# Sums of log-decays on TensorE from two rounded float32r parts in place of one float32 operand

## The diff under test

`around` and `behind` become float32r. The logs `la` are copied by ScalarE into a rounded part `la_high`; VectorE subtracts it from `la` into a rounded part `la_low`. Each sum becomes two float32r products into the same bank, one for each part. The sums in spans (L312) go on reading `la` itself. Two masks of the setup are first built in unused parts of other tiles, and GpSimd has one more copy there.

```diff
+        la_parts = [arena.rounded(f"la_{x}", [HH, D]) for x in ("high", "low")]
...
-        around = sb("around", [P, P])
-        behind = sb("behind", [P, P])
+        around = sb("around", [P, P], F32R)
+        behind = sb("behind", [P, P], F32R)
...
             def sums_of_logs(m):
-                pe.wait_ge(la_ready, m + 1)
+                pe.wait_ge(la_low, m + 1)
                 if m > 0:
                     pe.wait_ge(turns_ready, m)
                 for b in range(2):
-                    ins = pe.matmul(sums_in[:, b, :], around[:, :], la[:, heads(b), 0, :], start=True, stop=True)
+                    for x, part in enumerate(la_parts):
+                        ins = pe.matmul(sums_in[:, b, :], around[:, :], part[:, heads(b), :], start=(x == 0), stop=(x == 1))
                 ins.then_inc(logs_summed, 1)
...
             def sums_behind(m):
...
                 for b in range(2):
-                    ins = pe.matmul(sums_in[:, b, :], behind[:, :], la[:, heads(b), 0, :], start=True, stop=True)
+                    for x, part in enumerate(la_parts):
+                        ins = pe.matmul(sums_in[:, b, :], behind[:, :], part[:, heads(b), :], start=(x == 0), stop=(x == 1))
                 ins.then_inc(behind_summed, 1)
...
+            def high_of_logs(m):                      # ScalarE
+                act.wait_ge(la_ready, m + 1)
+                if m > 0:
+                    act.wait_ge(behind_summed, m)
+                act.activation(la_parts[0][:, :, :], la[:, :, 0, :], ACT.Copy).then_inc(la_high, 1)
...
                     inverse_divisor(i + 1)
+                    high_of_logs(i + 1)
                 if i in STEPS:
                     take_queries(i, 0)
...
+            def low_of_logs(m):                       # VectorE
+                vec.wait_ge(la_high, m + 1)
+                if m > 0:
+                    vec.wait_ge(behind_summed, m)
+                vec.tensor_tensor(la_parts[1][:, :, :], la[:, :, 0, :], la_parts[0][:, :, :], ALU.subtract).then_inc(la_low, 1)
...
                     mask(i - 1, 1)
+                if i + 1 in STEPS:
+                    low_of_logs(i + 1)
                 if i in STEPS:
                     keys_to_end(i)
```

More of the change, by code:

```diff
@@ L42, in build @@
     ROUNDER = 1.5 * 2.0 ** 23
-    CONSTS, VECTOR_CONSTS = 36, 4
+    CONSTS, VECTOR_CONSTS = 37, 4
     NESTED = 4
@@ L99, in split_in_place @@
                 return self.take([words]), self.rounded(name, [words], at)[:, :]
-        arena = Arena("arena", 50400)
+        arena = Arena("arena", 50672)
         ident = sb("ident", [P, P])
-        causal = sb("causal", [P, P])
         causal_i = sb("causal_i", [P, P], I32)
@@ L154, in build @@
         ex_sum = sb("ex_sum", [P, 2])
-        iota_i = sb("iota_i", [P, P], I32)
         tok_i = sb("tok_i", [P, TILES], I32)
@@ L227, in build @@
                                         "divisor_logged", "divisor_inverted"))
+        la_high, la_low = (sem(f"decay_la_{x}") for x in ("high", "low"))
         bounded, la_ready, la_copied, tangent_ready, half_angled, left_ready, left_shared, angle_ready = (
@@ L1340, in keep @@
                                           channel_multiplier=per_row).then_inc(const_step, 1)
+            causal, iota_i = flat(q_t[0])[:, P:2 * P], flat(k_t[1])[:, 0:P].bitcast(I32)
             pool.memset(ident[:, :], 0.0).then_inc(const_step, 1)
             pool.memset(causal[:, :], 1.0).then_inc(const_step, 1)
-            pool.memset(around[:, :], 0.5).then_inc(const_step, 1)
-            pool.memset(behind[:, :], 0.5).then_inc(const_step, 1)
+            whole, behind_f = (flat(t)[:, 0:P] for t in (q_t[1], k_t[0]))
+            pool.memset(whole, 0.5).then_inc(const_step, 1)
+            pool.memset(behind_f, 0.5).then_inc(const_step, 1)
             pool.memset(spans[:, :], 0.5).then_inc(const_step, 1)
@@ L1352, in _ @@
             keep(causal[:, :], 0, [[1, P]], -1)
-            keep(behind[:, :], -1, [[-1, P]], 1)
+            keep(behind_f, -1, [[-1, P]], 1)
             keep(carry[:, :], 1 - P, [[0, P]], 1)
             keep(before[:, :], -1, [[1, P]], -1)
-            keep(around[:, :], 0, [[1, P]], -1)
+            keep(whole, 0, [[1, P]], -1)
             first = flat(q_t[0])[:, 0:P]
@@ L1360, in _ @@
             pool.wait_ge(const_step, 14)
-            keep(around.rearrange("p (n b) -> p n b", b=16), 0, [[-16, 8], [0, 16]], 1)
+            keep(whole.rearrange("p (n b) -> p n b", b=16), 0, [[-16, 8], [0, 16]], 1)
             keep(first.rearrange("p (n b) -> p n b", b=16), 0, [[-16, 8], [0, 16]], 1)
@@ L1367, in _ @@
             pool.wait_ge(const_step, 19)
-            pool.tensor_tensor(around[:, :], around[:, :], first, ALU.subtract).then_inc(const_step, 1)
+            pool.tensor_tensor(around[:, :], whole, first, ALU.subtract).then_inc(const_step, 1)
             keep(spans[:, 0:4], -8, [[-32, 4]], 1)
@@ L1385, in _ @@
             pool.tensor_copy(iota_f[:, :], iota_i[:, :]).then_inc(const_step, 1)
+            pool.tensor_copy(behind[:, :], behind_f).then_inc(const_step, 1)
             pool.tensor_copy(part_f[:, :], tok_i[:, 0:1]).then_inc(const_step, 1)
```

## The program it belongs to

```python
def _attn_ref(q, k, v, a_re, a_im):            # B, H, S, D = 4, 8, 768, 48
    mag = np.sqrt(a_re * a_re + a_im * a_im)
    scale = np.minimum(mag, 0.999) / (mag + 1e-06)
    a_re_n, a_im_n = (a_re * scale, a_im * scale)
    for t in range(S):
        new_re = ar * S_re - ai * S_im
        new_im = ar * S_im + ai * S_re
        S_re, S_im = (new_re + k_t v_t^T, new_im)
        y[:, :, t] = q_t S_re
def reference(...):
    x = attention output as rows (3072, 384)
    x = moe(x)          # 8 experts, top 1, hidden 1024, skip gate
    return ffn(x)       # max of three products (384 -> 768), then w_out
```

## The kernel as it stood

| what | before |
|---|---|
| time, median of 3 runs | 993.21 us (984.38 to 1005.34) |
| the profiled execution's own time | 982.17 us |
| its span | 980.4 us, granted TensorE clock 0.882 of full |
| busy: TensorE, VectorE, ScalarE | 873.8, 549.9, 469.0 us |
| attention, 50 to 400 us of the span | from 80 to 88% of full clock in each of four stretches |
| 150 to 250 us: TensorE, VectorE, ScalarE busy | 93.32, 81.23, 75.81 us |
| L298 (`around`), 48 records, shortest / median / longest | 486 / 847 / 979 ns |
| L305 (`behind`), 48 records, shortest / median / longest | 486 / 486 / 561 ns |
| ScalarE L655, Copy of 128x768 (`copy_logs`) | 0.85 us |
| VectorE L943, product of 128x768 | 0.95 us |
| first record of L298 | at 14.7 us, after VectorE L938 (`log_of_decay`) |

### Profiler output for the unedited kernel

How to read it: one execution, slowest core, us unless ns; L and a number is a source line. 1 busy time by engine, 2 the same in 40 slices (tenths; PEclk the granted TensorE clock), 3 DMA queues, 4 the chain that set the end, 5 groups by cost and what they waited for, 6 DMA issues and landing times.

```text
span 980.4 us, 21529 instructions
## 1 busy us (share of the span) xinstructions
PE 873.8 (89%) x9314; PEld 777.6 (79%) x9314; DVE 549.9 (56%) x744; ACT 469.0 (48%) x636; POOL 66.6 (7%) x85
## 2 busy tenths in 40 slices
PE   2578999989988999999459999968999999999997
PEld 1366887887878888888459999966898989898987
DVE  3689697877889669745547677522313131413231
ACT  6878667858887668531136565411212121212111
POOL 3000000000000000000022353310000000000000
PEclk9579689878888879767569999987999999999999
DMA  8213222531541350161365576312010101000000
GB/s 171 56 33 67 49 70 47 114 84 34 115 102 51 80 114 11 41 221 57 133 221 197 184 243 217 112 42 73 1 65 1 65 1 58 7 33 1 25 9 33
DMA packets 155047, 79.31 MB, mean 81 GB/s; under 512 B 128131, under 2 KB 149404, under 8 KB 154946
## 3 DMA queue, kind: packets, MB, share of 16 engines
q1 hardware_dynamic: 152898, 72.39, 26.8%
q0 software_dynamic: 2048, 5.46, 1.6%
HBM read 61.36 MB, written 17.32 MB: 80 GB/s over the span
## 4 chain that ended last, share of the span: by engine, by line
PE 77%; ACT 7%; issue 6%; DVE 5%; DMA 4%; SPq 0%; POOL 0%; POOLq 0%; ACTq 0%; DVEq 0%
PE bank L591 8%; PE scores L575 8%; PE sums_bank L575 8%; PE bank L575 7%; PE bank L514 7%; PE bank L385 5%; PE bank L384 5%; PE bank L331 5%; PE bank L399 3%; DMA arena<-x_rows,arena 3%; PE sums_bank L312 3%; PE bank L422 3%; PE scores L367 2%; PE sums_bank L323 2%; PE sums_bank L298 2%
## 5 line engine op out<-in xcount | busy, mean ns | idle before, releaser
L1016 DVE TENSOR_TENSOR arena<-arena 96x512 f32<-96x512 f32 (+1 forms) x96 | 98.4, 1083 | 6.3 <-PE bank L385 2.5
L886 ACT ACTIVATE ffn_h_high<-arena 128x512 fp32r<-128x512 f32 x36 | 22.8, 632 | 154.6 <-DVE arena L1320 154.6
L385 PE MATMUL bank<-arena 128*128 128x48 f32 x384 | 87.7, 330 | 0.0
L708 ACT ACTIVATE arena<-bank 96x512 f32<-96x512 f32 x96 | 53.8, 587 | 64.6 <-PE bank L331 64.6
L384 PE MATMUL bank<-arena 96*128 96x48 f32 x320 | 76.3, 328 | 0.9 <-ACT arena L724 0.9
L331 PE MATMUL bank<-ident,arena 128*96 128x128 f32 x384 | 67.7, 328 | 9.4 <-DVE arena L981 8.7
L385 PEld LDWEIGHTS bank<-arena 128*128 128x128 f32 x384 | 74.5, 249 | 0.0
L358 PE MATMUL scores<-arena 96*32 96x32 f32 x1536 | 59.3, 206 | 11.3 <-issue 7.9
L331 PEld LDWEIGHTS bank<-ident,arena 128*96 128x96 f32 x384 | 55.0, 163 | 18.1 <-DVE arena L981 10.3
L1317 DVE TENSOR_TENSOR arena<-bank,arena 128x512 f32<-128x512 f32 x18 | 12.5, 692 | 98.1 <-PE bank L575 98.1
L384 PEld LDWEIGHTS bank<-arena 96*128 96x128 f32 x320 | 64.6, 250 | 1.0 <-issue 1.0
(11 more groups left out here) (204 smaller groups left out, 2351.7 us busy)
## 6 DMA issues: line engine op xcount, KB each, us to landing
arena<-in_moe_w SPq DMA_DIRECT2D x24, 512.0 KB, 4.6
arena<-in_moe_w SPq DMA_DIRECT2D x8, 1536.0 KB, 7.5
x_rows<-arena SPq DMA_DIRECT2D x24, 192.5 KB, 2.8
arena<-in_a_re SPq DMA_DIRECT2D x24, 192.0 KB, 3.8
arena<-in_a_im SPq DMA_DIRECT2D x24, 192.0 KB, 3.8
arena<-in_q SPq DMA_DIRECT2D x24, 192.0 KB, 3.7
arena<-in_k SPq DMA_DIRECT2D x24, 192.0 KB, 3.7
arena<-in_v SPq DMA_DIRECT2D x24, 192.0 KB, 3.6
```

Of the source, the lines that this page charges most:

```text
L385: ins = pe.matmul(y, a_mats[:, hh, :], v_tok[n % 2][:, hh, :], start=(c == 0), stop=True)
L708: act.activation(dst[m % 2][0:2 * D, 4 * g4:4 * g4 + 4, :].rearrange("p a t -> p (a t)"), tr_bank[turn[kind, 4 * m + g4]][0:2 * D, :], ACT ...
L1016: return vec.tensor_tensor(dst, src, factors[m % 2][0:2 * D, :, col:col + count].unsqueeze(3).to_broadcast([2 * D, HH, count, 16]), ALU.mult)
```

## Forecast, written ahead of the run

TensorE was taken to bound the attention, busy 93 of 100 us. 12 x (1.2 - 0.5 + 0.3) = 12 us, up to 20, less about 1.5 for the start, plus a few for VectorE's waits: 14 us taken; 979 us, 965 to 991.

## Measured

New time over old: 1.0113, so slower.

The changed kernel took 1001.71 us (median of 4 runs, 994.03 to 1004.49), the kernel before 991.88 us (median of 4, 984.38 to 1005.34). The ratio is 1.0113, with a 95% interval of 1.0058 to 1.0167: slower by 1.1%, where 1.4% faster had been forecast. The two profiled executions took 982.17 and 1002.68 us; that is the quick end of the runs before and the middle of the runs after, so their 20 us overstate the difference by about half.

What follows compares the result with a forecast made beforehand.

Steps and rivals of the forecast that it cites:

- The products: In the attention's sums of logs: two rounded products replace each float32 one; behind 1.29 to about 0.7 us, around 2.56 to about 1.35.
- The split fits: Each step's split adds 0.85 us of ScalarE and 0.95 us of VectorE, fitting idle times of 2.74 and 3.24 us.
- The start: Only the first step, with nothing to hide the split behind, should start some 2.5 us later; about 1.5 us counted.
- the sum is 12 x (1.2 - 0.5 + 0.3): Over 12 attention steps: sums around gain 1.2 us, clock takes back 0.5, sums behind keep 0.3; 12 us in all.
- the two terms 1.2 and 0.3: Gain per step: 1.2 us from shorter sums around; 0.3 of 0.6 us from sums behind, the exponential swallowing the rest.
- The clock: After the shorter sums around, more of what follows runs at half clock: 0.5 us lost a step.
- a few us: Added gain for waits of VectorE that shorten too, on the way to 14 us; no closer size given.
- the prediction's rival: Low part handed over late in most steps, TensorE pauses over 1 us, stays at half clock: about 1004 us; no own chance.

## Looking back

### Why the prediction was wrong

The prediction had the products fall to about half, the split fit into idle time of ScalarE and VectorE, the first step start 2.5 us later, and 12 to 14 us of gain, with 0.5 us a step given back by the clock.

- **The products: right.** The sums around fell from 2.56 to 1.28 us in the step that was read in both kernels, and the sums behind took 0.7 us in nine steps of twelve; in the other three they ran at half clock.
- **The split fits: right as to waits.** In the step read, the low part was done 3.1 us ahead of the sums; beyond the first step TensorE waited for it 2.5 us in all, 2.2 of them in the second step. With the split kept and both sums float32 as before, the kernel took 1.0074 of the time before (1.0031 to 1.0118). But with neither split nor short products, only the changed setup and places of tiles, it took 1.0056 (1.0007 to 1.0104). The prediction gave neither a price, and the runs do not tell the two apart.
- **The start: the sums right, the rest by the clock.** The first sums begin at 17.0 instead of 14.7 us, as forecast, and the first factors (GpSimd's first copy) come 3.1 us later. Only 1.1 us of these are there when the sums in spans begin (22.94 instead of 21.86 us); the others come from these sums running at half clock (5.3 instead of 2.9 us). The kernel with only the setup and the places of tiles changed, whose first sums begin at 14.7 us, had its first factors 3.4 us later in the same way.
- **The step that failed: "the sum is 12 x (1.2 - 0.5 + 0.3)", the 1.2 us above all.** It took the TensorE time on the chain of waits for time that would leave the path. The chain names the engine that ended last, not by how much. ScalarE's own row to the same exponential (two copies of queries, one of outputs, a table load of 1.28 us) ended at 185.08 us, the sums at 185.34: 0.26 us was all there was to gain, and 0.27 us arrived. For the sums behind ScalarE waited 0.30 us in the same step. In all, in the kernel before ScalarE waited 0.9 us for the sums around and 1.2 us for the sums behind in eleven steps (waits over 0.15 us), numbers that were there to be read. What the two terms 1.2 and 0.3 stand for is the stretch from the first product around to the first of the sums in spans, which wait for the second of these exponentials. It was forecast 1.5 us shorter in each step, ahead of the clock; it fell from 77.0 to 73.9 us in eleven steps, 0.28 us each, and in eight of them it stands at 6.71 or 6.72 us, a length that the kernel before already had at its shortest. With the split left out of eleven steps and the short products kept, it is 6.71 or 6.72 us in ten of eleven steps, and the kernel took 1.0067 of the time before (1.0010 to 1.0124). With the float32 sums behind issued twice in the kernel before, 12 x 1.3 us or 1.6% more of TensorE, the kernel took 1.0169 (1.0089 to 1.0250): to lengthen the sums costs in full, to shorten them brings almost nothing.
- **The clock: the direction as forecast, the size open.** Lost at half clock were 123.8 us with the change; the kernel before lost 117.3 to 121.6 in the later comparisons, mean 119.2. That is some 5 us, where 6 us were allowed for, but the record counts up to 17 us at the start of the change's profile as full clock that ran at half, so the true difference may be several times larger. With the table load ahead of the exponential taken out as well, the stretch to the sums in spans did fall, to 64.8 us in eleven steps; yet 19 us more were lost at half clock than in the kernel before without that load (136.2 against 117.1), and the kernel took 1.0105 of the time before where that one took 0.9940. There the time lost at half clock outweighs the gain.
- **The sum itself.** 12 x (1.2 + 0.3) is 18 and not 20 us, and 12 us less 1.5 of the start is 10.5; the step from there to 14 us rests on "a few us" that no row prices. The time of 1001.7 us is near the 1004 us of the prediction's rival, a low part that comes late in most steps, but not by that way: it came late in the second step only.

The main cause of the outcome: the shorter sums shorten the steps by almost nothing, since ScalarE, held by its copies and the table load, reaches the exponential when it did before (3.06 instead of 3.33 us after its first copy of queries, for 1.28 us less TensorE), and the sums in spans begin 6.71 us behind the first sum around as they did in the kernel before's best steps. This is why no gain came. Why the kernel became 10 us slower is only in part shown: the first factors come 3 us later, and more time is lost at half clock. The setup and the places of tiles alone took 0.56%, about half of the slowdown, with the same late first factors, so these parts overlap and cannot be added up. Between the stretches to the sums in spans the two profiled executions differ by 11.1 us, 9.5 of them lost at half clock, but one profile of each kernel cannot tell how much of that is the change's. What lowers the clock stays open: it read 0.875 with the products issued twice, 0.868 with the sums behind alone, 0.876 with the sums around alone and 0.873 with float32 sums and the split, against 0.877 to 0.882 for the kernel before in its four comparisons, and the error at the start of the record can be larger than these differences.

The Trainium skill says in "TensorE: Matmul & The Clock Gate", section "What's actually happening", that the default state is throttled and activity releases the throttle; the first step agrees, where the clock rose behind 2.9 us of products, and in other runs only later.

### What to carry to other kernels

Before a piece on the chain of waits is counted as gain, read how long its consumer really waited for it: here 0.9 and 1.2 us in eleven steps, where 1.5 us in each of twelve were counted. Follow the consumer's own queue back as well; a table load or a copy that ends 0.3 us earlier is the next limit, and to shorten one side of such a pair brings almost nothing while to lengthen it costs in full. Where the granted clock moves between two levels, freed time of a few microseconds can be lost to it, so a change of under 1.5% needs many runs and a run of its own for each of its parts, its setup included. Check the record of the clock against the lengths of products before its mean is compared.

### What the runs showed of the hardware

- The table load took 1283 ns whether or not the set was already in; taking out one redundant load in each of 12 steps made the kernel before 0.6% faster (0.9940, 0.9900 to 0.9980). The Trainium skill, "ScalarE activation tables: per-element evaluation and per-set limits", section "What a function is on this engine", states the same 1283 ns and that two functions in one set need no switch.
- From 14 to 30 us of the kernel after the clock's record says 1.00, while the 29-column products of L314 took 342 ns in the mean, against 247 ns in the kernel before at full clock (which itself reads 0.84 there, with its first products at half clock). The record and the durations disagree, and the durations show the level: what lies before the first recorded change (51.5 us here) is counted as full. The Trainium skill warns in "TensorE: Matmul & The Clock Gate", section "Seeing it yourself", that the clock's events have been seen to be unreliable; here they are so at the start of the trace.
- One-pass products of 384 columns start 0.17 us apart at full clock and 0.32 us apart at half; a float32 product of the same columns takes two records 0.32 us apart at full clock.
